# A transform and two expert layers: the first fold sums by accumulating loads, expert weights split in quarters

## The diff under test

The four quarters of a batch are laid out as a direct half and a mirrored half. For batches 1 to 7 the direct half is loaded by SyncE and GpSimd issues a second load that adds the mirrored half into the same buffer. For batch 0 both halves are loaded plainly and VectorE adds them. `fold` has four steps in place of eight. The buffer holds two batches. Scatters are unrolled by batch. Each weight instruction of VectorE becomes four.

```diff
-        "x_fold": np.ascontiguousarray(fold).reshape(B, 2, P, 2 * NC * D),
+        "x_direct": np.ascontiguousarray(direct).reshape(B, P, 2, 2 * NC * P),
+        "x_mirror": np.ascontiguousarray(mirror).reshape(B, P, 2, 2 * NC * P),
...
+            def load_x(b):
+
+                if b > 1:
+                    sp.wait_ge(sm["fold"], FOLDS * (b - 2) + 2)
+                else:
+                    for h in range(2):
+                        sp.wait_ge(*x_summed(0, h))
+                sp.dma_start(xin[:, b % 2], a["x_direct"][b]).then_inc(x_here(b)[0], 16)
...
-            load_x(0, 1)
+            first_x(1)
+            load_x(1)
             for cl in (0, 1, 2, 3):
                 sp.dma_start(ctab[cl], a[f"c_t{cl}"]).then_inc(sm[f"tabs{cl}"], 16)
-            next_x(1, 0)
-            next_x(1, 1)
+            load_x(2)
...
+            def sum_x(b):
+
+                pool.wait_ge(*x_here(b))
+                nc.gpsimd.dma_start(xin[:, b % 2], a["x_mirror"][b], accum_op=ALU.add, max_dma_last_dim=4 * 2 * NC * P).then_inc(sm[f"x_sum{b % 2}"], 16)
...
                 for c in range(NT):
+                    if c == NT // 2 and b + 4 < B:
+                        sum_x(b + 4)
...
-            with pool.Fori(0, B // 2) as j:
-                scatter(2 * j, 0)
-                scatter(2 * j + 1, 1)
+            for b in range(1, 4):
+                sum_x(b)
+            for b in range(B):
+                scatter(b, b % 2)
...
+                j = i - 2
+                if i < 2:
+                    dve.wait_ge(*x_summed(b, i))
+                    if b:
+                        dve.wait_ge(sm["fold"], FOLDS * b)
+                    for q in range(2):
+                        last = v.tensor_tensor(sides[:, q, i], xin[:, b % 2, i, 0:NC * P], xin[:, b % 2, i, NC * P:],
+                                               ALU.subtract if q else ALU.add)
                 else:
-                    j = i - 6
-                    dve.wait_ge(sm["fold"], 8 * b + 6)
+                    dve.wait_ge(sm["fold"], FOLDS * b + 2)
                     for q in range(2):
...
+            def pieces(q):
+
+                n = w_cols[q] // 4
+                return [slice(j * n, (j + 1) * n) for j in range(4)]
...
-                v.tensor_scalar(part(i, 0)[:, 0, :], staged(i)[0][:, 0:w_cols[0]], wsc[:, i % 2, 1, 0:1], None,
-                                ALU.mult).then_inc(sm["w_hi0"], 1)
+                for piece in pieces(0):
+                    last = v.tensor_scalar(part(i, 0)[:, 0, piece], staged(i)[0][:, piece], wsc[:, i % 2, 1, 0:1], None, ALU.mult)
+                last.then_inc(sm["w_hi0"], 1)
...
+            first_sum(0)
             fold(0, 0)
-            fold(0, 1)
             start()
-            for i in range(2, 8):
+            first_sum(1)
+            for i in range(1, FOLDS):
                 fold(0, i)
```

More of the change, by code:

```diff
@@ L68 @@
 RING = 8
+FOLDS = 4
 PREP = (7, 0, 1, 2, 3, 4, 5, 6)
@@ L139, in laid_out @@
     idx = np.stack([n, N - n, N // 2 + n, N // 2 - n])
-    fold = x[:, idx.reshape(2, 2, P, NC)].transpose(0, 1, 3, 2, 4, 5)
+    rows = idx.reshape(2, 2, P, NC)
+    direct = x[:, rows, 1:P + 1].transpose(0, 3, 1, 2, 4, 5)
+    mirror = x[:, rows[:, ::-1], D - 1:P - 1:-1].transpose(0, 3, 1, 2, 4, 5)
     d = 1 + np.arange(P)
@@ L287, in carve @@
         return ap.rearrange(f"p ({' '.join(names)}) -> p {' '.join(names)}", **dict(zip(names[1:], shape[2:])))
-    xin = carve([P, 2, 2 * NC, D])
-    sides = carve([P, 2, 2, 2, NC * P])
+    xin = carve([P, 2, 2, 2 * NC * P])
+    sides = carve([P, 2, 2, NC * P])
     assert used[0] <= 3 * WEXP
@@ L367, in fft_phase @@
         "consts", "tabs0", "tabs1", "tabs2", "tabs3", "small_in", "bias_in", "zero_rows", "init", "initpe", "initact",
-        "initpool", "x_in0", "x_in1", "fold", "s_done", "ev_done", "g_done", "d_done", "ab_done",
+        "initpool", "x_first0", "x_first1", "x_in0", "x_in1", "x_sum_first0", "x_sum_first1", "x_sum0", "x_sum1", "fold", "s_done", "ev_done", "g_done", "d_done", "ab_done",
         *(f"w_in{q}_{p}" for q in range(2) for p in sorted(set(STAGE))), "w2t_in", "w_sumsq", "w_all", "corr", "w_scale", "w_hi0", "w_hi1", "w_lo",
@@ L384, in w_in, with x_here, x_summed @@
         return sm[f"w_in{q}_{STAGE[i]}"], 32 * STAGE[:i + 1].count(STAGE[i])
+    def x_here(b):
+        return sm[f"x_in{b % 2}"], 16 * (b // 2 + b % 2)
+    def x_summed(b, h):
+        return (sm[f"x_sum{b % 2}"], 16 * (b // 2 + b % 2)) if b else (sm[f"x_sum_first{h}"], 1)
     def place_free(eng, i):
@@ L389, in place_free @@
         if e == 0:
-            eng.wait_ge(sm["fold"], 8 * (B - 1) + 4)
+            eng.wait_ge(sm["fold"], FOLDS * (B - 1) + 2)
         elif e < 3:
-            eng.wait_ge(sm["fold"], 8 * B)
+            eng.wait_ge(sm["fold"], FOLDS * B)
         elif e < 6:
@@ L413, in one, with first_x @@
                 return t[bass.ds(b, 1)] if not isinstance(b, int) else t[b:b + 1]
-            def load_x(b, h):
-                sp.dma_start(xin[:, h].rearrange("p c d -> p (c d)"),
-                             one(a["x_fold"], b)[:, h].rearrange("b p c -> (b p) c")).then_inc(sm[f"x_in{h}"], 16)
+            def first_x(h):
+                for i, t in enumerate(("x_direct", "x_mirror")):
+                    sp.dma_start(xin[:, i, h], a[t][0, :, h]).then_inc(sm[f"x_first{h}"], 16)
+            def load_x(b):
[5 more added lines that the diff above has]
+                sp.dma_start(xin[:, b % 2], a["x_direct"][b]).then_inc(x_here(b)[0], 16)
             def load_w(i, q):
@@ L425, in load_w @@
                 elif STAGE[i] == "own2":
-                    sp.wait_ge(sm["fold"], 8 * B)
+                    sp.wait_ge(sm["fold"], FOLDS * B)
                 elif STAGE[i] in ("own4", "own5"):
@@ L438, in load_w2t @@
                 sp.dma_start(w2t[:].rearrange("p k f -> p (k f)"), a["w2_turned"][PREP[i], r]).then_inc(sm["w2t_in"], 16)
[L440 to L445, removed]
+            first_x(0)
             for t, n in ((small, "c_small"), (ident, "c_ident"), (ids, "c_ids"), (oob, "c_oob")):
@@ L471, in _ @@
                              zrow[:].unsqueeze(1).to_broadcast([P, 2, ROW])).then_inc(sm["zero_rows"], 16)
-            next_x(2, 0)
-            next_x(2, 1)
+            load_x(3)
             for b in range(1, B - 1):
-                if b + 2 < B:
-                    next_x(b + 2, 0)
-                    next_x(b + 2, 1)
+                if b + 3 < B:
+                    load_x(b + 3)
                 load_w2t(b - 1, 1)
@@ L770, in fold @@
             def fold(b, i):
[L773 to L790, removed]
-                else:
-                    j = i - 6
-                    dve.wait_ge(sm["fold"], 8 * b + 6)
@@ L794, in fold @@
                     for q in range(2):
-                        last = v.tensor_tensor(folds[:, 2 * j + q].rearrange("p c d -> p (c d)"), sides[:, q, 0, 0],
-                                               sides[:, q, 1, 0], ALU.subtract if j else ALU.add)
-                    last.then_inc(sm["fold"], 1)
+                        last = v.tensor_tensor(folds[:, 2 * j + q].rearrange("p c d -> p (c d)"), sides[:, q, 0],
+                                               sides[:, q, 1], ALU.subtract if j else ALU.add)
@@ L799, in spectrum, with first_sum @@
+                last.then_inc(sm["fold"], 1)
+            def first_sum(h):
+                dve.wait_ge(sm[f"x_first{h}"], 32)
+                for s in range(2):
+                    part_ = slice(s * NC * P, (s + 1) * NC * P)
+                    last = v.tensor_tensor(xin[:, 0, h, part_], xin[:, 0, h, part_], xin[:, 1, h, part_], ALU.add)
+                last.then_inc(sm[f"x_sum_first{h}"], 1)
             def spectrum(b, cl):
@@ L848, in weight_high @@
                 place_free(dve, i)
-                v.tensor_scalar(part(i, 0)[:, 0, :], staged(i)[0][:, 0:w_cols[0]], wsc[:, i % 2, 1, 0:1], None,
-                                ALU.mult).then_inc(sm["w_hi0"], 1)
+                for piece in pieces(0):
+                    last = v.tensor_scalar(part(i, 0)[:, 0, piece], staged(i)[0][:, piece], wsc[:, i % 2, 1, 0:1], None, ALU.mult)
+                last.then_inc(sm["w_hi0"], 1)
             def weight_low(i, q):
                 dve.wait_ge(sm[f"w_hi{q}"], i + 1)
-                v.scalar_tensor_tensor(part(i, q)[:, 1, :], staged(i)[q][:, 0:w_cols[q]], wsc[:, i % 2, 1, q:q + 1],
-                                       part(i, q)[:, 0, :], ALU.mult, ALU.subtract).then_inc(sm["w_lo"], 1)
+                for piece in pieces(q):
+                    last = v.scalar_tensor_tensor(part(i, q)[:, 1, piece], staged(i)[q][:, piece], wsc[:, i % 2, 1, q:q + 1],
+                                                  part(i, q)[:, 0, piece], ALU.mult, ALU.subtract)
+                last.then_inc(sm["w_lo"], 1)
             def by_expert(name, T):
@@ L967, in batch @@
                     ahead(0)
-                    ahead(1)
                     spectrum(b, 2)
```

(18 more changed lines are left out.)

## What the kernel has to compute

```python
def attn(x):                       # x: (8, 3072, 256) float32
    X = np.fft.fft(x, axis=1)
    X = np.fft.fft(X, axis=2)
    return X.real.astype(np.float32)

def moe(x, w_gate, w1, w2):        # 8 experts, w1 (8, 256, 1024), w2 (8, 1024, 256)
    probs, expert_idx = softmax(x @ w_gate), argmax(x @ w_gate)
    for e in range(E):
        mask = expert_idx == e
        out[mask] = gate_w[mask, None] * (np.maximum(x[mask] @ w1[e], 0.0) @ w2[e])

out = moe2(moe(attn(x).reshape(24576, 256)))   # moe2: logits from normalised rows and embeddings
```

## Baseline

| what | before |
|---|---|
| median time | 2739.41 us |
| profiled execution, its time | 2735.43 us |
| its span | 2733.6 us |
| TensorE busy in the span | 2538.6 us (93%) |
| VectorE busy in the span | 1631.8 us (60%) |
| GpSimd busy in the span | 744.9 us (27%) |
| 100 to 150 us: PE, DVE, ACT, POOL busy | 45.02, 44.15, 27.57, 39.79 us of 50 |
| 350 to 400 us: PE, DVE, ACT, POOL busy | 3.29, 32.11, 27.83, 32.16 us of 50 |

### One profiled run, no edit

How to read it: one execution, slowest core, us unless ns; L and a number is a source line. 1 busy time by engine, 2 the same in 40 slices (tenths; PEclk the granted TensorE clock), 3 DMA queues, 4 the chain that set the end, 5 groups by cost and what they waited for, 6 DMA issues and landing times. The chain is left out here.

```text
span 2733.6 us, 78081 instructions
## 1 busy us (share of the span) xinstructions
PE 2538.6 (93%) x21544; PEld 2176.6 (80%) x21545; DVE 1631.8 (60%) x5490; ACT 1136.6 (42%) x2732; POOL 744.9 (27%) x715
## 2 busy tenths in 40 slices
PE   7989629999999999999999959999999999999997
PEld 4656418888888888888888848888888888888886
DVE  7888657888787888787888843333333333333332
ACT  1545654555555555555555523232323232323232
POOL 0577751222222222222222211111111111111111
PEclk9999859999999999999999979999999999999999
DMA  6564751222222222222221543212121212121210
GB/s 254 194 243 167 259 161 41 78 78 78 78 78 74 77 70 78 77 78 73 78 75 59 205 150 50 52 47 54 46 53 45 54 46 51 46 54 46 50 46 22
DMA packets 219727, 243.80 MB, mean 89 GB/s; under 512 B 152609, under 2 KB 175149, under 8 KB 212913
## 3 DMA queue, kind: packets, MB, share of 16 engines
q1 hardware_dynamic: 187136, 147.88, 19.7%
q0 software_dynamic: 29040, 76.53, 7.9%
q10 hardware_dynamic: 3392, 17.84, 1.8%
HBM read 117.14 MB, written 101.87 MB: 80 GB/s over the span
## 5 line engine op out<-in xcount | busy, mean ns | idle before, releaser
L1435 PE MATMUL m_y_ps<-wall,m_h 128*128 x9888 | 1133.4, 275 | 23.8 <-DVE m_h L1654 10.9
L1411 PE MATMUL m_h_ps<-m_xT,wall 128*128 128x256 f16 x9888 | 1116.3, 273 | 19.2 <-DMA m_xT<-rows 15.8
L1435 PEld LDWEIGHTS m_y_ps<-wall,m_h 128*128 128x128 f16 x9888 | 956.9, 98 | 170.5 <-issue 39.5
L1411 PEld LDWEIGHTS m_h_ps<-m_xT,wall 128*128 x9888 | 967.4, 98 | 136.0 <-issue 20.3
L1514 ACT ACTIVATE m_h<-m_h_ps 128x512 f16<-128x512 f32 x824 | 481.3, 598 | 877.5 <-PE m_h_ps L1411 876.0
L1654 DVE SCALAR_TENSOR_TENSOR m_h<-m_h_ps,m_h 128x512 f16<-128x512 f32 x824 | 550.6, 689 | 371.6 <-ACT m_h L1514 359.4
L1839 POOL DMA_INDIRECT rows<-m_xout,m_dest x206 | 227.3, 1103 | 883.5 <-DVE m_xout L1660 841.7
L1839 POOL DMA_INDIRECT out<-m_xout,m_dest x206 | 200.3, 972 | 907.1 <-ACT m_xout L1526 873.8
L517 POOL DMA_INDIRECT rows<-rowbuf,dest x192 | 236.5, 1232 | 136.6 <-ACT rowbuf L560 86.2
L1543 ACT ACTIVATE m_sq<-m_y_ps 128x256 f32<-128x256 f32 x206 | 77.1, 379 | 340.8 <-PE m_y_ps L1435 340.8
L1673 DVE TENSOR_SCALAR m_sc<-m_tailB,winv 128x2 f32<-128x2 f32 x103 | 23.6, 229 | 277.4 <-PE m_y_ps L1435 277.4
(11 more groups left out here) (227 smaller groups left out, 1842.2 us busy)
## 6 DMA issues: line engine op xcount, KB each, us to landing
m_xin<-rows SPq DMA_DIRECT2D x103, 258.0 KB
wall<-in_x_fold SPq DMA_DIRECT2D x16, 1536.0 KB, 8.5
m_wf<-in_moe_w SPq DMA_DIRECT2D x32, 512.0 KB, 5.8
w_parts<-m_wparts SPq DMA_DIRECT2D x16, 1024.0 KB, 8.5
wall<-w_parts ACTq DMA_DIRECT2D x16, 1024.0 KB, 4.9
wall<-in_moe_w SPq DMA_DIRECT2D x28, 512.0 KB, 7.4
w2t<-in_w_turned SPq DMA_DIRECT2D x16, 512.0 KB, 3.8
rows<-zrow SPq DMA_DIRECT2D x14, 258.0 KB, 5.5
```

The lines of the kernel that those rows point to most:

```text
L1411: last = t.matmul(h_ps[:, f // 2, f % 2, :], w[:, wp, c, f * P:(f + 1) * P], xT[:, par, xp, c, :], start=(n == 0), stop=(n == 3 * KC - 1))
L1435: last = t.matmul(y_ps[:, r, 0:cols], h[:, par, hp, f, r * P:(r + 1) * P], w[:, wp, f, 0:cols], start=(n == 0), stop=(n == 3 * FC - 1))
```

## Timing with the edit

New time over old: 0.9932, so faster.

The kernel after the change took 2720.45 us (median of 4 runs, 2714.14 to 2721.91) against 2738.68 us before; the ratio is 0.9932 with a 95% interval of 0.9920 to 0.9944, which is 15 to 22 us. Times of one kernel differ by some us between executions, so single profiles are compared within the first stage.

A forecast was written before the change was run, and what follows sets the result against it. The prediction took GpSimd's scatters to pace the first stage, with nearly no idle time. Its terms, 12 + 5 - 3 - 5 = 9 us less, gave 2730 us, range 2712 to 2748.

The forecast's parts named there:

- GpSimd 20 us less: First stage, GpSimd: net saving claimed from fewer folds and shorter weight instructions, less the added loads; 20 us.
- The quarters: VectorE's weight instructions of 2.35 us, quartered: scatters wait for shorter ones, giving GpSimd about 18 us.
- The folds: VectorE's folds per batch, halved from 16 to 8: should give back about 10 us of GpSimd time.
- Four accumulating loads between scatters: Loads issued on GpSimd between scatters: estimated at two scatters' price, 2 us each, 8 us cost in all.
- 12 us before the last routing: First stage up to the last routing: about 12 of GpSimd's 20 us saved come there.
- 5 us lost at the start: Kernel start: tables queue behind a load waiting for VectorE's first sums, so TensorE begins transforming an estimated 5 us later.
- 5 us gained and 3 us lost behind the last routing: Stage's last 47 us: shorter idle gaps may give 5 us; quartering lengthens four experts by 3 us in all.
- The other side: First stage: 1.5 MB accumulating transfers starve GpSimd some 5 us at each of four; about 2750 us; chance of slower 0.21.

## Looking back

### Why the prediction was right, and where its sizes were off

The forecast was 9 us less, with a range that held the measured time; 18 us less were measured (2738.68 to 2720.45 us). Direction and main mechanism were right; what ended the stage behind the last routing was not seen, and that part was mis-sized.

**The main cause.** GpSimd's 192 scatters set the pace of the first stage, and VectorE stretched them: 236.5 us in sum before, 206.3 us after; the next stage began 17.5 us sooner. That it is the stretching, and not VectorE's saved time, is shown by two runs of the changed kernel with the same time of VectorE added in two forms. With eight one-input reductions per batch the scatters took 205.0 us and the kernel 2718.7 us; with eight equally long two-input additions they took 220.8 us and the kernel 2730.3 us. Both parts of the change contribute: quartering the weight instructions alone brought the kernel to 2729.9 us, and the accumulating loads without the quarters to 2730.4 us. The Trainium skill, "SBUF — State Buffer", section "SBUF: two separate sides", says that VectorE and GpSimd share one pair of ports, held for a whole instruction, and names VectorE instructions with two inputs in SBUF among those that take it, though only against a GpSimd instruction that reads SBUF. If issuing a scatter is such an instruction, which the section does not say, the 220.8 us beside additions and the 205.0 us beside reductions agree. That a second input, and not the larger output, is what counts was not tested by itself.

**GpSimd 20 us less.** Right: GpSimd's last scatter ended at 388.3 us before and at 367.8 us after. Its terms were roughly right, and their errors partly cancel. The quarters, weight instructions in four, were put at 18 us; alone they took 14.4 us from the scatters, and undoing them in the changed kernel put 21.5 us back. The folds, half as many, were put at 10 us; without the quarters they took 8.7 us, with them 15.8 us. Most of that spread is a few scatters that waited for a whole run of fold instructions: two of 8.00 and 4.29 us in the kernel with the quarters alone, one of 4.53 us in the changed kernel. Taken at the 1.43 us that is usual beside such runs, an estimate, the quarters give 24 to 25 us and the folds 8.7 to 9.4. Four accumulating loads between scatters were put at 2 us each; they took 1.35 us, 5.4 in all. In no term were two pauses of 3.5 and 3.1 us on GpSimd after the change, ahead of the last two batches' scatters, where it waited for ScalarE's rows; before, it waited 0.95 us at most there. In those places the scatters no longer set the pace.

**12 us before the last routing, 5 us lost at the start.** Net 7 us were forecast; the last routing came 9.6 us sooner (340.40 to 330.85 us). The start was overpriced: the transform began 6.5 us later, but the first scatter only 0.4 us later. Putting the tables ahead of the waiting load moved the first scatter by 2.6 us and the next stage by 3.2 us, so the late tables cost about 3 us. That less work before the first scatter paid them back fits VectorE's busy time in the first 100 us (58.9 us after, 77.9 before), but was not tried alone.

**5 us gained and 3 us lost behind the last routing.** This is the step that failed: "the stage's last 47 us, after the last routing, are mostly VectorE's weight work". VectorE's work was there, but it was not what ended the stage. Before, VectorE was done at 387.8 us and GpSimd's last scatter ended at 388.3; GpSimd then waited for the landing and ran a `DRAIN` instruction of 7.7 us, to 397.3 us, and the next stage began at 397.6. After, the last scatter ended 11.8 us before VectorE, a `DRAIN` of 9.0 us lay hidden behind VectorE's work, and the next stage followed VectorE in 0.6 us. From the last routing to the end of the last scatter GpSimd took 47.9 us before and 36.9 after, and 36.7 with the quarters alone: that is the quarters' work and not shorter idle gaps; VectorE's stretch grew by 1.3 us only (47.4 to 48.7 us). So 8 us were gained where 2 were forecast. With the weight instructions whole GpSimd again ended after VectorE, and a gap of 11.2 us was back, 9.0 of it the `DRAIN`; with the quarters alone GpSimd ended 11.8 us before VectorE, and the gap was 0.6 us. The last rows of the stage in the trace before, who ends and who follows, show this.

**The other side, scatters held back by the accumulating transfers.** It did not come about. From the first accumulating load between scatters (107.6 us) to 294 us GpSimd never paused more than 0.31 us; the two pauses behind that come long after the last such load, issued at 212.8 us, had landed. A scatter's median time to landing went from 4.6 to 5.1 us. Whether the loads' place, halfway through a batch's scatters, is what kept enough filled buffers ahead was not tried.

What sets the length of the `DRAIN` is not shown: it took 7.7 us in the two kernels without accumulating loads and 9.0 us in the five with them, which also issue their scatters unrolled by batch.

### What to carry to other kernels

Where GpSimd issues transfers without a pause, look at the spread of its instruction times: 0.97 us in the clear and up to 2.9 beside certain VectorE instructions, as in the kernel before, is a cost that VectorE's busy share does not show. Then it is the form and the length of VectorE's instructions that count, not their total: splitting them can pay even though it adds work to VectorE. And before pricing the tail of a stage, see which engine's last record the next stage follows, the sequencer's instructions included: here a GpSimd that ended last added its `DRAIN` of 7.7 to 9.0 us to the stage, and one that ended 12 us earlier did not.

### What the runs showed that was not expected

A scatter that begins together with a run of two-input instructions can wait for the whole run, although most get through between two of them. In the kernel with two-input additions one waited for all eight, and so did one in the kernel with the quarters alone, also 8.00 us, while the kernel with reductions in between issued its scatters beside folds at 1.87 us at most. From the timeline of the kernel with additions:

```profile
137.57 8.00 POOL L536 DMA_INDIRECT rows<-rowbuf,dest  x1 [0.31 <-issue]
137.69 1.82 DVE L802 TENSOR_TENSOR wall<-wall 128x768 f32<-128x768 f32 x2
139.43 1.82 DVE L804 TENSOR_TENSOR wall<-wall 128x768 f32<-128x768 f32 x2
141.17 1.82 DVE L802 TENSOR_TENSOR wall<-wall 128x768 f32<-128x768 f32 x2
142.91 1.82 DVE L804 TENSOR_TENSOR wall<-wall 128x768 f32<-128x768 f32 x2
...
149.73 1.43 POOL L536 DMA_INDIRECT rows<-rowbuf,dest  x1 [0.31 <-issue]
```

The first row ends at 145.57 us, behind the last addition; the last row, beside a shorter run, took 1.43 us. What decides between the two was not tried.

Not only instructions with two inputs stretch a scatter. In the kernel before, the one at 363.98 us, beside a `TENSOR_SCALAR` with one input (128x2048, float32 to float16, 1.28 us from 364.02), took 1.44 us.

The quarters cost VectorE little: four of 128x512 took 2.74 us against 2.35 us for one of 128x2048. And an accumulating load of 1536 KB landed in 12.7 us (median), a plain one of the same size in 12.4 us in the same kernel; plain loads vary more, with medians of 8.5 and 7.6 us in the kernels with reductions and with additions, where the accumulating ones took 12.4 and 11.8.
